# Attention and two MLPs on one core: scores and values moved to the seams behind down-products, maxima ahead of the rectifier

**Trace summary.** How to read it: one execution, slowest core, us unless ns; L and a number is a source line. 1 busy time by engine, 2 the same in 40 slices (tenths; PEclk the granted TensorE clock), 3 DMA queues, 4 the chain that set the end, 5 groups by cost and what they waited for, 6 DMA issues and landing times.

```text
span 1132.9 us, 18870 instructions
## 1 busy us (share of the span) xinstructions
PE 1126.9 (99%) x6006; PEld 1028.7 (91%) x6007; DVE 868.5 (77%) x2090; ACT 643.2 (57%) x1502; POOL 427.5 (38%) x405
## 2 busy tenths in 40 slices
PE   9999999999999999999999999999999999999998
PEld 7999999999999999999999888888888888888887
DVE  6888888888888888888444798997666897666675
ACT  7876656566666565655344555565445565444453
POOL 6997777777777776775244000000000000000000
PEclk9999999999999999999999999999999999999999
DMA  8353212112121121220212645578211178211054
GB/s 293 120 182 107 84 64 91 63 62 91 63 91 62 63 91 62 81 82 12 104 38 71 227 149 213 205 252 284 77 53 59 38 247 273 94 40 73 1 192 162
DMA packets 35800, 130.72 MB, mean 115 GB/s; under 512 B 3472, under 2 KB 7952, under 8 KB 33424
## 3 DMA queue, kind: packets, MB, share of 16 engines
q1 hardware_dynamic: 34528, 128.14, 33.2%
q10 hardware_dynamic: 1200, 1.70, 0.4%
HBM read 106.24 MB, written 23.59 MB: 115 GB/s over the span
## 4 chain that ended last, share of the span: by engine, by line
PE 94%; POOL 3%; DMA 1%; DVE 1%; issue 1%; ACT 1%; SPq 0%; DVEq 0%; POOLq 0%; ACTq 0%
PE bank L833 15%; PE bank L835 15%; PE bank L834 15%; PE bank L839 10%; PE bank L840 10%; PE bank L841 10%; PE pair_ps L839 5%; PE pair_ps L840 5%; PE pair_ps L841 5%; PE pair_ps L853 2%; PE pair_ps L924 2%; POOL w_first L730 1%; POOL kq L715 0%; DMA y_stage<-w 0%; DMA pairs_early<-pairs 0%
## 5 line engine op out<-in xcount | busy, mean ns | idle before, releaser
L774 POOL TENSOR_TENSOR g_lo<-g_raw,g_hi 128x384 fp32r<-128x384 f32 x96 | 97.5, 1016 | 78.8 <-ACT g_hi L1249 78.8
L840 PE MATMUL bank<-yc,ws 128*128 128x512 f32 x324 | 126.0, 389 | 0.0
L839 PE MATMUL bank<-yc,ws 128*128 128x512 f32 x324 | 126.0, 389 | 0.0
L841 PE MATMUL bank<-yc,ws 128*128 128x512 f32 x324 | 126.0, 389 | 0.0
L1249 ACT ACTIVATE g_hi<-g_raw 128x384 fp32r<-128x384 f32 x128 | 67.3, 526 | 92.2 <-DVE g_raw L1625 88.9
L1581 DVE STREAM_TRANSPOSE pt_turned<-prob 32x128 f32<-32x128 f32 x384 | 115.5, 301 | 4.6
L1211 ACT ACTIVATE prob<-prob,neg_max 96x128 f32<-96x128 f32 x220 | 85.7, 391 | 45.4 <-DVE neg_max L1555 45.2
L1625 DVE SCALAR_TENSOR_TENSOR g_raw<-g_neg,al,bank 128x384 f32<-128x384 f32 x128 | 78.7, 614 | 42.6 <-ACT g_neg L1241 39.6
L1241 ACT ACTIVATE g_neg<-bank 128x384 f32<-128x384 f32 x128 | 62.9, 491 | 81.0 <-PE bank L835 80.5
L1419 ACT ACTIVATE p_split<-p_all 128x512 fp32r<-128x512 f32 x126 | 77.2, 630 | 53.1 <-PE bank L841 39.3
L1601 DVE TENSOR_REDUCE x_raw<-pair_ps 64x384 f32<-64x768 f32 x56 | 53.2, 950 | 60.7 <-PE pair_ps L924 60.6
(11 more groups left out here) (197 smaller groups left out, 3227.6 us busy)
## 6 DMA issues: line engine op xcount, KB each, us to landing
wo_parts<-wo_dram SPq DMA_DIRECT2D x42, 768.0 KB, 4.8
u_raw<-units SPq DMA_DIRECT2D x53, 576.0 KB, 3.7
wr<-w_ab SPq DMA_DIRECT2D x18, 1024.0 KB, 5.1
wo_dram<-wo_stage SPq DMA_DIRECT2D x14, 768.0 KB, 8.7
y_dram<-y_stage SPq DMA_DIRECT2D x6, 768.0 KB, 4.2
out<-o_stage SPq DMA_DIRECT2D x9, 512.0 KB, 4.7
y_stage<-w SPq DMA_DIRECT2D x16, 256.0 KB, 2.9
wr<-y_dram SPq DMA_DIRECT2D x8, 512.0 KB, 5.6
```

The source lines that it names most:

```text
L774: nc.gpsimd.tensor_tensor(g_lo[:, j % 2], g_raw[:, :], g_hi[:, j % 2].bitcast(F32), ALU.subtract)\
L839: nc.tensor.matmul(out_ap, w_hi, m_hi, start=first, stop=False, skip_group_check=True)
L840: nc.tensor.matmul(out_ap, w_hi, m_lo, start=False, stop=False, skip_group_check=True)
L841: return nc.tensor.matmul(out_ap, w_lo, m_hi, start=False, stop=True, skip_group_check=True)
```

**Old kernel.**

- time, median of 3: 1134.1 us (1133.71 to 1134.45)
- profiled execution: its time: 1134.74 us
- profiled execution: its span: 1132.9 us
- granted TensorE clock: 1.0 in the whole run
- PE busy: 1126.9 us (99%)
- PEld (weight loads) busy: 1028.7 us (91%)
- DVE (VectorE) busy: 868.5 us (77%)
- ACT (ScalarE) busy: 643.2 us (57%)
- POOL (GpSimd) busy: 427.5 us (38%)
- chain that ended last: PE 94%, POOL 3%, DMA 1%, DVE 1%

**Computes.**

```python
for c in range(nc):                         # chunks of 32 queries, per batch and head
    k_full = concat([mem_k, k[l_start:r_end]])
    v_full = concat([mem_v, v[l_start:r_end]])
    scores = scale * q_c @ k_full.T
    a = exp(scores - max(scores))
    out[c] = (a / (sum(a) + 1e-9)) @ v_full
...
h = x @ w_in                                # 3072 x 512 @ 512 x 2048
g = maximum(h, 0) + alpha * minimum(h, 0)
x = g @ w_out                               # 2048 -> 512
...
out = ((x @ w_a) * (x @ w_b)) @ w_out2      # 512 -> 1536 -> 512
```

**Patch.** In tiles 1 to 6 the scores of the next unit move from between an up-product and a down-product to ahead of the even up-product (behind the down-product before it), and the values move from the middle of the odd up-product to ahead of it (also behind a down-product). VectorE takes the maxima ahead of the even chunk's rectifier, ScalarE splits the probabilities ahead of its part of the even rectifier, and GpSimd takes the low part of the probabilities ahead of its work on values and queries. Tile 0 keeps its order.

```diff
--- before.py
+++ after.py
@@ -788,12 +788,12 @@
                 for c in range(HEADS):
                     u = (t + 1) * HEADS + c
                     more = attention == 2 or c < HEADS - 2
+                    lo_pt(u, c % 2)
                     if more:
                         lo_v(u + 2, c + 2)
                         pool.wait_ge(v_lo_done, pv_count(u + 2))
                         lo_q(u + 2, c + 2)
                         pool.wait_ge(q_lo_done, kq_count(u + 2))
-                    lo_pt(u, c % 2)
                     lo_g(t, 2 * c)
                     if more:
                         lo_k(u + 2, c + 2)
@@ -983,6 +983,9 @@
                         down(t, 0, True)
                         mix(u, 0, True)
                         continue
+                    scored = attention == 2 or (attention and c < HEADS - 1)
+                    if not first and scored:
+                        score(u + 1, (c + 1) % 2)
                     up(t, 2 * c, x_at, first)
                     if first and c == 1:
                         down(t, 1, True)
@@ -994,14 +997,17 @@
                         continue
                     if first:
                         transpose_probs(u)
-                    if attention == 2 or (attention and c < HEADS - 1):
                         score(u + 1, (c + 1) % 2)
                     if c:
                         down(t, 2 * c - 1, first)
                     elif not first:
                         down(t - 1, CH1 - 1, False)
-                    values = (u, c, attention == 2 or c < HEADS - 1) if attention else None
-                    up(t, 2 * c + 1, x_at, first, values)
+                    if first:
+                        up(t, 2 * c + 1, x_at, True, (u, c, True))
+                    else:
+                        if attention:
+                            mix(u, c, scored)
+                        up(t, 2 * c + 1, x_at, False)
                     down(t, 2 * c, first)
 
 
@@ -1275,10 +1281,13 @@
 
                 for c in range(HEADS):
                     u = (t + 1) * HEADS + c
+                    if not first:
+                        split_pt(u, c % 2, False)
                     bend(t, 2 * c, first)
                     if first and c == 1:
                         hi_v(u + 2, 3)
-                    split_pt(u, c % 2, first)
+                    if first:
+                        split_pt(u, c % 2, True)
                     hi_g(t, 2 * c, first)
                     if first and c == 0:
                         hi_w(W_PROLOGUE)
@@ -1645,6 +1654,8 @@
                 for c in range(HEADS):
                     u = (t + 1) * HEADS + c
                     more = attention == 2 or (attention == 1 and c < HEADS - 1)
+                    if more and not first:
+                        softmax_max_parts(u + 1, (c + 1) % 2, half if c < HEADS - 1 else half_after)
                     bend(t, 2 * c, first)
                     if first:
                         split_pt(u, c % 2)
@@ -1656,9 +1667,8 @@
                         normalise(u + 1, 1)
                         sum_x(u, c, x_at)
                         continue
-                    if more:
+                    if first:
                         softmax_max_parts(u + 1, (c + 1) % 2, half if c < HEADS - 1 else half_after)
-                    if first:
                         lo_g(t, 2 * c)
                     if c == 0 and not first:
                         empty_y(t - 1)
```

**After the run.** The kernel now needs 0.99% more time.

The changed kernel takes 1145.85 us (median of 5, 1144.96 to 1146.64) against 1134.45 us for the kernel before: 1.0099 times the time, 95% interval 1.0085 to 1.0113. It is slower by 11.4 us, 0.24 us for each of the 48 units.

The account below looks back on a forecast made before the run. The prediction took TensorE, 99% busy, to bound the kernel, with only the seam to save, about 0.3 us of at most about 2.4 us. It forecast 1133.8 us, no change that counts, with a range of 1131.0 to 1137.5 us.

Parts of the forecast that it names:

- TensorE sets the time where the change acts: In tiles 1 to 6, TensorE, busy for 99% of the span, sets the time; the change removes and adds no product.
- nothing else lies on the path unless a wait appears there: Besides TensorE, nothing was expected on the path that sets the kernel's end, unless a wait appeared there.
- the seam would save about 0.3 us in all: Where scores and values meet up- and down-products on TensorE: at most about 2.4 us over 48 units, about 0.3 us expected.
- the VectorE chain would settle about a microsecond earlier and keep the slack: On VectorE: as scores come about 2 us earlier, the whole chain settles about a microsecond earlier, which keeps the slack.
- The way to slower that was named: GpSimd awaits transposes, even chunk's low half slips over 1 us, TensorE waits 0.15 us a unit: about 1141 us; slower: 0.23.

**Why the prediction was wrong.**

**The main cause.** The change's order on GpSimd brings the low part of the keys to the time at which VectorE normalises the probabilities. The normalising then stands blocked: its median goes from 0.69 to 1.59 us. It lies on a closed ring of VectorE and ScalarE (transposes, maxima, even rectifier, high half, exponentials, normalising, odd rectifier, next transposes), which so comes to 9.47 us a unit (one head's attention beside two chunks, an even and an odd one), over the 9.26 us that TensorE took. TensorE meets the lateness as a wait of about 0.26 us for the low half of each even chunk. With the inverse sums put in PSUM, so that the normalising has one operand in SBUF, and all else as changed, the normalising took 0.68 us and the kernel 1135.9 us: 10 of the 11.4 us were back. With GpSimd's order alone put back it took 1136.65 us, with the key operation cut to 32 columns 1136.29 us.

This bears out a rule of the Trainium skill (SBUF — State Buffer, Who interferes with whom): a VectorE instruction with two SBUF inputs contends with a GpSimd instruction that reads SBUF. By the same page of the Trainium skill (SBUF: two separate sides), whichever of the two starts first has the shared ports for its whole length, and the other is blocked. The trace agrees: at 404.44 the normalising found GpSimd's low part of the keys running, which ended at 405.48, and ended itself at 406.03, 0.55 us later and 0.9 us later than by its own 0.69; with one operand in PSUM the same overlap cost nothing.

**That TensorE sets the time where the change acts**, and that nothing else lies on the path unless a wait appears there, was right of the kernel before and did not hold after: the prediction took it from a 99% busy engine without adding up the next longest ring. Taking 0.9 us of blocking from the ring leaves about 8.6 us, 0.7 us under TensorE's unit; no other part of the change uses that up, as with the block removed the unit was 9.26 us again.

**That the seam would save about 0.3 us in all.** The prediction counted on a smoother passage where products of the attention meet those of the MLP. That saved nothing that shows: with the block removed the unit took as long as before, and the scores and values of the changed kernel cost 0.48 and 0.42 us, against 0.47 and 0.42 before. This term was small and its miss does not matter.

**That, with earlier scores, the VectorE chain would settle about a microsecond earlier and keep the slack.** This is the step that failed. It treated each operation as of fixed length wherever it lands, and the normalising grew by 0.9 us. The slack went instead: from 175 to 520 us VectorE waited 44.2 us for the value products before and 12.1 us after, and 40.7 us with the inverse sums in PSUM. It also overlooked that, with the maxima first, the high half of the even chunk stands between them and the exponentials on ScalarE (401.94 to 402.37 in the timeline after), which lengthens the ring; that share is read from the timeline and not shown by a run of its own. The maxima moved alone, in the kernel before, cost nothing (1134.55 us, ratio 0.9993 to 1.0012).

**The way to slower that was named** (GpSimd waits for the transposes, the low half of the even chunk slips, TensorE waits 0.15 us a unit, 1141 us) had the right place and more than half of the size: TensorE does wait there, 0.26 us a unit. Its mechanism was incomplete: GpSimd's wait by itself fits into the slack, as the run with the inverses in PSUM shows, where GpSimd still waited for the split (46.3 us in 37 waits from 175 to 520 us) and TensorE waited for nothing in that stretch. It got a chance of 0.23 and no place in the range, which ended at 1137.5 us.

**What stays open.** The three runs that recover the time (32 columns of the keys, GpSimd's order put back, the inverses in PSUM) end 1.4 to 2.0 us above the kernel before (ratios 1.0011 to 1.0021). In the profiles of the first two the last down-product matmul of the first MLP starts at 619.4 and 619.3 us, 618.2 before, and what follows takes as long as before; 0.7 us of that is one wait for the maxima at the start of tile 1, and the cause of the rest is not known. In the profile of the third, 1.7 us of its lateness is there at the very first up-product (23.0 against 21.3 us).

**Why the parts of the change belong together.** With VectorE and ScalarE in their old order and TensorE in the new one, the kernel took 1181.03 us: the maxima, behind a rectifier that awaits the even up-product, come too late for values that stand ahead of the odd one.

**What to carry to other kernels.**

When the bottleneck engine is 99% busy, add up the next longest closed ring over the in-order engines before moving work on them, and compare it with the bottleneck's period: here the margin, without the block, was about 0.7 us a unit. When an order on GpSimd changes, ask which VectorE operation will now run beside it and whether that one reads two SBUF operands; here one of them in PSUM, and that one only four numbers a partition, took the conflict away. An operation that takes longer at unchanged shape may be a wait in disguise, as here: read the minimum, median and maximum of its line, not only the idle column.

**What the runs showed of the hardware.**

The operand that brings the block may be tiny: the second input of the normalising is four inverse sums a partition, broadcast, and yet the operation stood until GpSimd's 128x512 subtraction was done (it ended 0.55 us behind it, and takes 0.69 us alone). The blocked time is counted as busy (VectorE 868.5 to 903.7 us) and appears in no wait. GpSimd can be the one that stands: its low part of the summed values started at 405.49, while the normalising ran on to 406.03, and took 1.41 us; in the run with the inverses in PSUM it took 1.02 us.
